# Value products of a gated convolution as three float32r products, with half of the convolution moved into the attention and the carry scanned in 12 tiles

## The edit

There are four parts.

- `x @ w_val` becomes three float32r products (high by high, low by high, high by low) instead of one float32 product. `w_val` is split by GpSimd in the last attention step. `x` is split into `x_hi` (ScalarE) and `x_lo` (VectorE, two chunks GpSimd) at the end of the attention.
- The first tap of a chunk is made in the attention step that follows it; 14 of the 32 further taps are made in steps 1 to 7 at units 8 and 10, two in the tail, four before the values and 12 between them. The products of the logits are put between the value groups.
- The carry is scanned within 12 tiles on 12 partitions at once and joined by three small products; no DMA is left in it. The routing is placed two tiles of `y` earlier.
- To make room, `qq` and `kk` have one buffer each and not two, several tiles share space, and the order of the loads is another.

```diff
+TAP_AT = 6
+X_HI_AT = {0: (0, 2), 2: (4, 6), 4: (1, 3, 5)}
+X_LO_AT = {2: (0, 2), 4: (4, 6)}
+CONV_AT = (8, 10)
+CONV_AT_END = (0, 2)
+CONV_EARLY = 4
-EXPERTS_AT = 4
-RANKS_AT = 5
+EXPERTS_AT = 2
+RANKS_AT = 3
...
-        qq = [sb(f"qq{r}", [P, 2, S]) for r in range(2)]
-        kk = [sb(f"kk{r}", [P, 2, S]) for r in range(2)]
+        qq = sb("qq", [P, 2, S])
+        kk = sb("kk", [P, 2, S])
...
+            load_v(0)
+            sp.dma_start(conv_sb[:, :, :], conv_wT.rearrange("(c p) k -> p c k", p=P)).then_inc(conv_in, 16)
+            place_hot(0)
             load_twice(1)
-            load_v(0)
             for n in range(STEPS):
-                place_hot(n)
                 if n + 2 < STEPS:
                     load_qk(n + 2)
+                if n + 1 < STEPS:
+                    load_v(n + 1)
+                if n + 2 < STEPS:
                     load_twice(n + 2)
                 if n + 1 < STEPS:
-                    load_v(n + 1)
+                    place_hot(n + 1)
...
+            split_weights(w_val_sb, w_val_hi, w_val_lo, w_val_in, w_val_split)
+            for j, n in enumerate(X_LO_POOL):
+                c, b = n // B, n % B
+                pool.wait_ge(x_hi_ready, X_HI_ORDER.index(n) + 1)
+                pool.tensor_tensor(x_lo[:, c, b, :], xT[:, c, b, PAD:], x_hi[:, c, b, :].bitcast(F32),
+                                   ALU.subtract).then_inc(x_lo_pool, 1)
...
+                if n == STEPS:
+                    for m in X_HI_AT.get(i, ()):
+                        high_x(m)
+                if i == TAP_AT and n > 0:
+                    if n == STEPS:
+                        high_x(STEPS - 1)
+                    tap(n - 1)
...
                         for c in range(CT):
-                            mm = pe.matmul(banks[n % 4][:, 0:HALF], w_val_sb[:, c, m * P:(m + 1) * P],
-                                           xT[:, c, b, PAD + g * HALF:PAD + (g + 1) * HALF],
-                                           start=(c == 0), stop=(c == CT - 1))
+                            pe.matmul(into, w_val_hi[:, c, m * P:(m + 1) * P], x_hi[:, c, b, half(g)],
+                                      start=(c == 0), stop=False)
+                            pe.matmul(into, w_val_lo[:, c, m * P:(m + 1) * P], x_hi[:, c, b, half(g)],
+                                      start=False, stop=False)
+                        if m == 0 and g == 0:
+                            pe.wait_ge(x_lo_ready, 4 + 2 * b)
+                            if b == 1:
+                                pe.wait_ge(x_lo_pool, 2)
+                        for c in range(CT):
+                            mm = pe.matmul(into, w_val_hi[:, c, m * P:(m + 1) * P], x_lo[:, c, b, half(g)],
+                                           start=False, stop=(c == CT - 1))
                         mm.then_inc(val_ready, 1)
-
+                        if m > 0 and b == 0 and g == 1:
+                            logits_of(m - 1)
+            logits_of(CT - 1)
...
+                if n > 0 and i in (CONV_AT if n < STEPS else CONV_AT_END):
+                    j = 2 * (n - 1) + (CONV_AT if n < STEPS else CONV_AT_END).index(i)
+                    conv(j // (KT - 1), j % (KT - 1) + 1)
...
-            for n in range(CT * B + 1):
-                if n < CT * B:
-                    conv(n)
-                if n > 0:
-                    gate_values(n - 1)
+            low_x(5)
+            low_x(STEPS - 1)
+            for k in range(1, KT):
+                conv(CONV_EARLY, k)
+            for n in range(4 * CT):
+                gate_values(n)
+                j = (CONV_EARLY + 1) * (KT - 1) + n
+                if j < CT * B * (KT - 1):
+                    conv(j // (KT - 1), j % (KT - 1) + 1)
...
-            eng.wait_ge(line_in, 32)
-            eng.tensor_tensor_scan(expert_line[:, :], carry_line[:, 0, :], carry_line[:, 1, :], 0.0,
-                                   ALU.mult, ALU.add).then_inc(line_ready, 1)
+            eng.wait_ge(carryT_copied, 1)
+            eng.tensor_tensor_scan(in_tile[:, 0, :], carry_rows[:, 0, :], carry_rows[:, 1, :], 0.0, ALU.mult, ALU.add)
+            link(eng.tensor_tensor_scan(in_tile[:, 1, :], carry_rows[:, 0, :], carry_rows[:, 0, :], 1.0,
+                                        ALU.mult, ALU.mult))
```

More of the change, by code:

```diff
@@ L115, in build @@
         gate, gate_start = top("gate", [P, CT, B, S], xT_start)
+        w_outT_sb, start = top("w_outT_sb", [P, CT, DM], xT_start)
+        gate_w, start = top("gate_w", [P, CT, D], start)
+        centT, start = top("centT", [P, P], start)
+        cent_n, start = top("cent_n", [P, 2, D], start)
+        cent_sq, start = top("cent_sq", [P, D], start)
+        cent, start = top("cent", [P, D], start)
+        assert start >= gate_start + 4 * 2 * B * S
         w1_odd, start = top("w1_sb1", [P, CT, F], end)
@@ L126, in build @@
         ctx = ExitStack()
[L128 to L133, removed]
-        qq = [sb(f"qq{r}", [P, 2, S]) for r in range(2)]
-        kk = [sb(f"kk{r}", [P, 2, S]) for r in range(2)]
+        queries_start = nc.sbuf_base
+        qA = [[sb(f"qA{r}{a}", [P, S], F32R) for a in range(2)] for r in range(2)]
+        qB = [[sb(f"qB{r}{a}", [P, S], F32R) for a in range(2)] for r in range(2)]
+        kA = [[sb(f"kA{r}{a}", [P, S], F32R) for a in range(2)] for r in range(2)]
+        kB = [[sb(f"kB{r}{a}", [P, S], F32R) for a in range(2)] for r in range(2)]
+        qq = sb("qq", [P, 2, S])
+        kk = sb("kk", [P, 2, S])
         qk = [sb("qk0", [P, 2, S]), nc.alloc_sbuf_tensor_at("qk1", [P, 2, S], F32, offset=w2_in_start)]
@@ L144, in build @@
         k_take = sb("k_take", [P, 1])
-        qA = [[sb(f"qA{r}{a}", [P, S], F32R) for a in range(2)] for r in range(2)]
-        qB = [[sb(f"qB{r}{a}", [P, S], F32R) for a in range(2)] for r in range(2)]
-        kA = [[sb(f"kA{r}{a}", [P, S], F32R) for a in range(2)] for r in range(2)]
-        kB = [[sb(f"kB{r}{a}", [P, S], F32R) for a in range(2)] for r in range(2)]
+        cent_s = sb("cent_s", [P, 6])
+        cent_w = sb("cent_w", [P, H, BLK])
         lgT = sb("lgT", [P, HALF])
@@ L174, in build @@
         shares = [sb(f"shares{i}", [P, HALF]) for i in range(2)]
-        assert nc.sbuf_base <= xT_start
+        assert nc.sbuf_base <= gate_start, (nc.sbuf_base, gate_start)
         ctx.close()
         ctx = everything
+        w1_sb = [sb("w1_sb0", [P, CT, F]), w1_odd]
+        w2_hi = [sb("w2_hi0", [P, FT, DM], F32R), w2_hi_odd]
+        w2_lo = [sb("w2_lo0", [P, FT, DM], F32R), w2_lo_odd]
+        x_hi = nc.alloc_sbuf_tensor_at("x_hi", [P, CT, B, S], F32R, offset=queries_start)
+        x_lo = nc.alloc_sbuf_tensor_at("x_lo", [P, CT, B, S], F32R, offset=queries_start + 4 * CT * B * S)
+        assert 8 * CT * B * S <= nc.sbuf_base - queries_start
+        start = nc.sbuf_base
+        room = sb("room", [P, 2 * FT * P + 2 * DM + ROW])
+        w_val_hi = nc.alloc_sbuf_tensor_at("w_val_hi", [P, CT, DM], F32R, offset=start)
+        hidden_hi = nc.alloc_sbuf_tensor_at("hidden_hi", [P, FT, P], F32R, offset=start)
+        hidden_lo = nc.alloc_sbuf_tensor_at("hidden_lo", [P, FT, P], F32R, offset=start + 4 * FT * P)
+        rowsT = nc.alloc_sbuf_tensor_at("rowsT", [P, CT, P], F32, offset=start + 8 * FT * P)
+        rows_out = nc.alloc_sbuf_tensor_at("rows_out", [P, DM], F32, offset=start + 8 * FT * P + 4 * DM)
+        rows_in = nc.alloc_sbuf_tensor_at("rows_in", [P, ROW], F32, offset=start + 8 * FT * P + 8 * DM)
+        assert start + 8 * FT * P + 8 * DM + 4 * ROW <= nc.sbuf_base
         y_row = sb("y_row", [P, TT, ROW])
@@ L189, in build @@
         carry_in = sb("carry_in", [P, 2, TT])
[L190 to L193, removed]
+        carry_rows = sb("carry_rows", [TT, 2, P])
+        in_tile = sb("in_tile", [TT, 2, P])
+        ends = sb("ends", [TT, 2, TT])
+        of_tiles = sb("of_tiles", [P, 4, TT])
+        tile_in = sb("tile_in", [P, TT + 1])
         chosen = sb("chosen", [P, TT, NE])
@@ L233, in build @@
         cent_w_ready = sem("cent_w_ready")
-        qq_in = [sem(f"qq_in{r}") for r in range(2)]
-        kk_in = [sem(f"kk_in{r}") for r in range(2)]
+        qq_in = sem("qq_in")
+        kk_in = sem("kk_in")
+        conv_in = sem("conv_in")
         qk_in = [sem(f"qk_in{r}") for r in range(2)]
@@ L267, in build @@
         pool_own = sem("pool_own")
-        weights_in = sem("weights_in")
+        w_val_in = sem("w_val_in")
+        w_out_in = sem("w_out_in")
+        w_val_split = sem("w_val_split")
+        x_hi_ready = sem("x_hi_ready")
+        x_lo_ready = sem("x_lo_ready")
+        x_lo_pool = sem("x_lo_pool")
+        logits_part = sem("logits_part")
         w1_here = [[sem(f"w1_here{r}{i}") for i in range(2)] for r in range(2)]
@@ L434, in load_w2 @@
                         .then_inc(w2_here[i % 2], 16)
-            for w, tile in ((w_val, w_val_sb), (w_out, w_out_sb)):
-                sp.dma_start(tile[:, :, :], w.rearrange("(c p) n -> p c n", p=P)).then_inc(weights_in, 16)
```

(115 more changed lines are left out.)

90 lines of the change are left out of this document (43 added, 47 removed).

## The computation

```python
# B, heads, S, head_dim = 2, 8, 768, 64; 16 clusters; d_model 512; 8 experts, F = 1024; conv kernel 5
q_assign = argmax(q_n @ c_n.T); k_assign = argmax(k_n @ c_n.T)
mask = q_assign[:, :, :, None] == k_assign[:, :, None, :]
attn = softmax(where(mask, scale * q @ k.T, -1e9)); x = attn @ v        # -> [B, S, 512]

for k in range(5):                                                      # causal, per channel
    gate_pre += conv_w[k] * xp[:, k:k + S, :]
y = (sigmoid(gate_pre) * (x @ w_val)) @ w_out

logits = y @ w_gate; local_gate = sigmoid(y @ w_local)
for s in range(S):
    fresh_e = argmax(logits[b, s])
    e = fresh_e if s == 0 or local_gate[b, s] < 0.5 else prev_e
    prev_e = e
    out[b, s] = softmax(logits[b, s])[e] * (relu(y[b, s] @ w1[e]) @ w2[e])
```

## The kernel as it stood

| what | value |
|---|---|
| time, median of 3 runs (lowest to highest) | 575.09 us (574.5 to 575.37) |
| the profiled execution: its time / its span | 576.82 / 575.1 us |
| PE busy, share of the span | 546.1 us, 95% |
| DVE busy | 353.5 us, 61% |
| ACT busy | 273.5 us, 48% |
| POOL busy | 129.7 us, 23% |
| chain of waits: PE, DMA, issue, DVE, ACT | 89%, 4%, 2%, 2%, 2% |
| granted TensorE clock, mean | 0.99 |

### Profiler output for the unedited kernel

How to read it: one execution, slowest core, us unless ns; L and a number is a source line. 1 busy time by engine, 2 the same in 40 slices (tenths; PEclk the granted TensorE clock), 3 DMA queues, 4 the chain that set the end, 5 groups by cost and what they waited for, 6 DMA issues and landing times.

```text
span 575.1 us, 10050 instructions
## 1 busy us (share of the span) xinstructions
PE 546.1 (95%) x3372; PEld 420.9 (73%) x3373; DVE 353.5 (61%) x649; ACT 273.5 (48%) x481; POOL 129.7 (23%) x133
## 2 busy tenths in 40 slices
PE   3789999999999999989999998999999999999994
PEld 1776767677777777745554447999999999999994
DVE  6486868686868687649982510555556547555551
ACT  3466767676767677644324110333334435333330
POOL 1727272727272720000000070010000000000100
PEclk9989999999999999999999998999999999999998
DMA  8905050505050105007930044616383274745641
GB/s 307 344 2 193 27 193 29 193 27 193 29 193 29 29 28 175 2 1 258 309 112 1 2 183 175 210 47 227 129 260 101 78 269 152 217 172 187 223 152 33
DMA packets 34427, 78.96 MB, mean 137 GB/s; under 512 B 4787, under 2 KB 6871, under 8 KB 34392
## 3 DMA queue, kind: packets, MB, share of 16 engines
q1 hardware_dynamic: 29464, 67.29, 35.1%
q0 software_dynamic: 2240, 6.31, 2.9%
q10 hardware_dynamic: 2688, 4.93, 2.7%
HBM read 63.52 MB, written 12.88 MB: 133 GB/s over the span
## 4 chain that ended last, share of the span: by engine, by line
PE 89%; DMA 4%; issue 2%; DVE 2%; ACT 2%; POOL 0%; SPq 0%; ACTq 0%; POOLq 0%; DVEq 0%
PE sq L953 20%; PE pv L814 12%; PE misc L796 11%; PE pv L965 5%; PE pv L966 5%; PE pv L970 5%; PE sq L885 4%; PE sq L872 4%; PE st L872 4%; PE st L885 3%; PE sq L785 3%; PE st L786 3%; PE st L785 3%; PE sq L786 3%; DMA qk<-in_qkT 2%
## 5 line engine op out<-in xcount | busy, mean ns | idle before, releaser
L953 PEld LDWEIGHTS sq<-rowsT,w_sb 128*128 128x128 f32 x1024 | 118.4, 194 | 2.8 <-DVE rowsT L1227 1.5
L953 PE MATMUL sq<-rowsT,w_sb 128*128 128x128 f32 x1024 | 118.6, 277 | 1.3 <-DVE rowsT L1227 1.3
L603 ACT ACTIVATE prob<-prob,row_min 128x768 f32<-128x768 f32 x96 | 89.3, 930 | 13.8 <-DVE prob L1064 13.5
L796 PEld LDWEIGHTS misc<-ident,prob 128*128 128x128 f32 x576 | 66.0, 142 | 29.4 <-ACT prob L603 15.5
L796 PE MATMUL misc<-ident,prob 128*128 128x128 f32 x576 | 81.9, 278 | 2.9 <-DVE probT L1071 1.8
L1071 DVE COPY probT<-misc 128x384 f32<-128x384 f32 x96 | 53.4, 557 | 45.9 <-PE misc L796 45.9
L1153 DVE TENSOR_TENSOR w_lo<-w_in,w_hi 128x1024 fp32r<-128x1024 f32 x64 | 74.4, 1221 | 4.2 <-ACT w_hi L682 3.7
L713 ACT ACTIVATE hidden_hi<-sq 128x512 fp32r<-128x512 f32 x32 | 19.1, 598 | 121.1 <-PE sq L953 121.1
L814 PE MATMUL pv<-probT,v_tok 128*64 128x384 f32 x384 | 72.3, 497 | 4.0 <-ACT lg_tok L582 2.3
L595 ACT ACTIVATE probT<-misc 128x384 f32<-128x384 f32 x96 | 47.0, 489 | 60.1 <-PE misc L796 60.1
L682 ACT ACTIVATE w_hi<-w_in 128x1024 fp32r<-128x1024 f32 x64 | 62.9, 1048 | 16.0 <-DMA w_in<-in_w 9.9
(11 more groups left out here) (176 smaller groups left out, 772.1 us busy)
## 6 DMA issues: line engine op xcount, KB each, us to landing
w_in<-in_w SPq DMA_DIRECT2D x32, 512.0 KB, 4.5
w_sb<-in_w SPq DMA_DIRECT2D x32, 512.0 KB, 3.4
qk<-in_qkT SPq DMA_DIRECT2D x8, 768.0 KB, 4.7
qq<-in_qqT SPq DMA_DIRECT2D x8, 768.0 KB, 6.1
kk<-in_kkT SPq DMA_DIRECT2D x8, 768.0 KB, 7.9
scattered<-blank SPq DMA_DIRECT2D x21, 257.0 KB, 6.9
rows_in<-scattered ACTq DMA_DIRECT2D x18, 257.0 KB, 3.9
v_tok<-in_v SPq DMA_DIRECT2D x16, 192.0 KB, 2.5
```

The costliest lines, as they stand in the source:

```text
L603: act.activation(p[:, :], p[:, :], ACT.Exp, scale=-1.0, bias=row_min[:, u % KEPT_MIN:u % KEPT_MIN + 1], accum_out=sums[k % 2][:, 2 * (j % ...
L796: mm = pe.transpose(misc[:, g, cols(j)], prob[u % KEPT][:, cols(3 * g + j)], ident[:, :])
L953: mm = pe.matmul(banks[f // 4][:, (f % 4) * P:(f % 4 + 1) * P], w1_sb[r][:, c, f * P:(f + 1) * P], rowsT[:, c, :], start=(c == 0), stop=(c ...
```

## Expected

The prediction took TensorE to bound the kernel wherever the change acts, through the attention and through the values. Its sum was 575.1 - 6.6 (values) - 1.5 (start) + 2 (attention) = 569.0 us, range 565.5 to 573.5.

## Measured

Run time went up by 1.9%.

The changed kernel takes 585.82 us (median of 4 runs, 583.0 to 589.06), the kernel before 574.95 us. The ratio is 1.0191, with a 95% interval of 1.0129 to 1.0253. It is about 11 us slower. The forecast was 6 us faster.

The account below looks back on a forecast made before the run.

Parts of the forecast that it names:

- Attention, +2 us: Attention steps: added ScalarE and VectorE taps mostly fit in waits on TensorE; 0.3 us lost in a step, 2 us in all.
- strongest way to the slower side: Seven attention steps: added work or late one-hot rows stop TensorE over 1.2 us each; about 577 us, chance of slower 0.05.
- Values, -6.6 us: Products with the values: 192 float32r products take about 34.6 us against 41.5 us; the stage gives about 6.6 us.
- The 1 us given back: Values stage: 1 us allowed for the splits of x and the four taps before the first gate product.
- Start, -1.5 us: Kernel start: one-hot rows no longer queue behind the second pair of loads; 1.5 of the 2.5 us wait comes back.
- Carry and routing, nothing: Stage of the y tiles: TensorE has tiles to work on throughout, so the shorter carry gives nothing.

## Afterwards

### Why the prediction was wrong

**The main cause.** The change put the loads of `qq` and `kk`, the operands that GpSimd splits for the next attention step, behind the loads of the values in the queue of the issuing engine. The loads of the values wait there until TensorE has multiplied the values of the step before (26.6 us the longest time). So `qq` left 6.6 us before the step's scores let GpSimd's split begin, and not 30 us before (issued at 66.65 us for 73.26 us; in the kernel before at 45.30 us for 75.39 us). This costs more than everything else in the change gives. The kernel before, with both its buffers and nothing changed but the place of these loads in the queue, took 587.2 us with the one-hot rows issued ahead of them and 587.1 us with the rows behind them, against 575 us. The changed kernel with the loads a whole step ahead again, which for that had its second buffers back, and with all its added work kept, took 572.18 us, 0.9927 of the time before (0.9899 to 0.9954). Early loads are therefore worth some 14 us (585.82 to 572.18).

**What the single buffers cost** was not measured. The trace of the changed kernel says that they did not hold the loads: the buffers for step 3 were free at 58.35 us, 8.3 us before the load left, and in the four steps after it was 7.4 to 8.3 us. In the kernel before, `qq` and `kk` landed at most 6.2 and 8.5 us after their issue. Issued at 58.4 us they would land by about 67 us, ahead of GpSimd's start at 73.26 us. By this estimate the single buffers, with the old place of the loads, cost none of these waits.

**How late loads cost.** There are two ways. Both are in the changed kernel, and undoing the first enlarged the second.
- As the change stands, the one-hot rows, which TensorE needs with the first score product of a step, queue behind 1.5 MB of `qq` and `kk`. They land 8.9 to 9.9 us after their issue and not 2.2, and TensorE waits five times, 10.3 us in all. The gaps between steps grow from 4.13 us to 5.8 to 6.8 us, 10.6 us in sum. In three steps VectorE's choice of clusters, 0.56 us before, also takes 1.8 to 2.65 us.
- With the rows issued first the gaps are 4.13 us again, but GpSimd splits `qq` and `kk` several us late. Its subtractions then fall on VectorE's choice of clusters, where that instruction took up to 4.39 us. That run took 586.57 us, no better. In the kernel before the subtractions end at about 118.2 us and that instruction starts at 118.51 us, and the other steps look the same: the schedule had a margin of 0.3 us that no share of busy time shows.

**Step by step.** The prediction's sum was -6.6 for the values, -1.5 for the start and +2 for the attention, 569.0 us.
- *Attention, +2 us.* This is the step that failed: +18.9 us by the traces. It was reasoned from ScalarE's and VectorE's idle time of 0.6 to 0.7 us a unit, against the taps' own durations. On that it was right. With early loads and all taps in, steps 1 to 6 lie 28.73 to 28.86 us apart, against 28.89 before, so the added taps cost nothing there. What it left out of the sum, and so put at nothing, was the transfers. It named the one-hot rows behind the next step's loads as its strongest way to the slower side, gave it over 1.2 us a step, 577 us and a chance of 0.05, where the steps 1 to 6 grew by 2.6 us each. It took no row for when those rows are issued and when they are needed, nor for when `qq` and `kk` can leave behind the values. The rows are issued at 69 us and needed at about 77 us, which leaves 8 us of room. Before, they landed 2 us after their issue; with 1.5 MB in front of them it took about 9.
- *GpSimd beside VectorE.* This had no term. GpSimd's subtraction for `w_val_lo` in the last step holds a tiny VectorE instruction for 3.56 us. It remains with early loads (3.50 us), and the last step is 3.9 us longer there than before, a stretch at the lower clock behind the stall included. The Trainium skill, "SBUF — State Buffer", section "Who interferes with whom", states that a VectorE instruction with two SBUF inputs, or in a 2-port mode, and a GpSimd instruction that reads SBUF exclude each other for the whole instruction. The traces agree: a two-input instruction went from 0.56 to 4.39 us, and one on 128 x 6 elements from 0.16 to 3.56, while VectorE's instructions that read PSUM kept their 0.95 us beside such subtractions (at 114.0 us in the run with the one-hot rows first). The instruction on 128 x 6 elements has one input; it would fall under the rule by its mode, and no trace shows the mode.
- *The clock.* This had no term either. Twice the granted clock fell to its lower level (1.2 GHz), for about 3.4 us each, behind a wait of TensorE in the attention. It read 0.57 of full speed over 208 to 212 us, after TensorE had been busy for only 1.21 of the 2 us before. At half speed each costs about half its length, 1.7 us, an estimate from these rows. The kernel before has one such stretch too, at 34 to 40 us, so the clock accounts for about 1.7 us of the attention's loss and not for 3.4.
- *Values, -6.6 us.* The mechanism was right, the size 4.7 us (45.8 us to 41.1 us). The products did run at 0.18 us each. The 1 us given back was too small. TensorE waited 1.40 us for the first `x_lo`, where a VectorE pair took 3.47 us and not 1.8 beside GpSimd's share of the same splits, 0.63 us for the first gate products, and again for the last, and the logits' products take 3.2 us in four parts and not 2.79.
- *Start, -1.5 us.* It was 2.9 us: the first score product starts at 18.2 and not 21.1 us, since the one-hot rows no longer follow the second pair of loads.
- *Carry and routing, nothing.* Right: from the first tile of y to the end there are 270.8 us, and were 271.3.

Together: 575.1 - 2.9 + 18.9 - 4.7 - 0.5 = 585.9 us, the span of the profiled execution.

**What stays open.** With the rows first, leaving 16 convolution instructions at one column took 581.92 us, 4.7 us less by the medians and 6.3 us by the ratios. Two of them stood on the chain in the tail; the rest is not explained. So with late loads the added work may cost a few us, though with early loads it did not. With the rows first and GpSimd's three late subtractions replaced by one-input instructions the time was 576.66 us, 9.9 us less, of which the traces place 5.8 us at the collisions and the stretch at the lower clock behind one of them. In these two runs the loads are late, and where the stalls fall differs from step to step. No run kept the single buffers and put the loads back ahead of the values, so what the buffers alone cost rests on the estimate above. The attention's loss of 18.9 us is 10.6 us in the gaps, 5.2 us inside the steps 1 to 6 and 3.1 us in the first and last step; the 5.2 us are not laid out instruction by instruction.

### What to carry to other kernels

A load leaves when its buffer is free and when everything ahead of it in its queue has left, waits included. Moving an issue behind one that waits can delay it by most of a step, as it did here, with or without a second buffer. Before counting the work that a change adds, write down for each transfer it touches when it is issued, what is ahead of it in the queue and when its tile is needed, and compare that with the room of the kernel before; and do the same for whatever starts when it lands. Where GpSimd works on SBUF beside a VectorE that bounds or nearly bounds, the moment at which it works is part of the schedule. When undoing one suspected wait changes nothing, look for where it went before dropping the theory.

### What the runs showed of the hardware

- A waiting VectorE instruction is not always let in between GpSimd instructions that follow each other closely. With the one-hot rows first, `is_best` started at 118.13 us and ended at 122.52 us, across the end of one GpSimd instruction and two whole subtractions (118.52 to 122.11 us). In the same step a small instruction on `sums` did finish between two subtractions, in 0.22 us.
- A small VectorE instruction can wait as well: one on 128 x 6 elements, 0.16 us elsewhere, took 3.56 us and ended with GpSimd's subtraction.
- GpSimd's one-input instruction on 128 x 2048 elements takes 1.91 us and its two-input one 4.55 us. The small VectorE instruction beside it took 1.06 us with the first and 3.88 us with the second.
